# One attention slot per chunk from the tenth chunk on, and another order of the work in layer-1 steps

### Which function is being tuned?

```python
for t in range(S):
    state = alpha[:, :, t, :, None] * state + np.einsum('bhd,bhe->bhde', k[:, :, t], v[:, :, t])
    y[:, :, t] = np.einsum('bhd,bhde->bhe', q[:, :, t], state)
x = y.transpose(0, 2, 1, 3).reshape(3072, 384)
# layer 1                                  # layer 2
h = x @ w_in                               h = x @ w_in
g = h if h >= 1, 0 if h <= -1,             g = h * np.cos(h)
    else (h + 1) ** 2 / 4
x = g @ w_out                              out = g @ w_out
```

### What does the change do?

From chunk 9 (`MERGED`) on, one slot holds keys times values of the chunk before, scores times values and queries times states of the chunk before that, and the scores of the new chunk. Keys times values of these chunks go to the free columns of the banks of y (`Z_BANK`). The masked scores get two buffers, the transposed queries and the decays of a half three. `w_raw` gets two buffers instead of three. In a step of layer 1 ScalarE splits the weights ahead of the attention's copies, and does the splits of x and the guards behind the gate's split; VectorE makes the weight's low part ahead of the gate's and the low part of x behind it. `pe_scores(FIRST)` moves between the first two hidden blocks.

```diff
-RAWS = 3
+RAWS = 2
...
-EASY = 2 * FIRST
-STARTS = {g: 3 * (g - FIRST) - 2 if g < EASY else 3 * FIRST - 2 + 4 * (g - EASY) for g in range(FIRST, CHUNKS)}
-SLOT_A = {s: g for g, s in STARTS.items() if g > FIRST}
-SLOT_B = {s + 2: g for g, s in STARTS.items()}
-SLOT_C = {s + (3 if g < EASY else 4): g for g, s in STARTS.items()}
-SPLIT_X = {s + 4: g // 2 for s, g in SLOT_C.items() if g % 2 == 1}
+MERGED = 2 * FIRST + 1
+EDGES = (15, 18, 22)
+
+
+def first_step(g):
+    if g <= MERGED:
+        return 3 * (g - FIRST) - 2
+    after = g - MERGED - 1
+    return EDGES[after] if after < len(EDGES) else 25 + 4 * (after - len(EDGES))
+
+
+def state_step(g):
+    if g < MERGED:
+        return first_step(g) + 3
+    step = first_step(g + 1) + (3 if first_step(g + 2) - first_step(g + 1) >= 4 else 2)
+    return step + (step % FT == 1)
+
+
+def mask_step(g):
+    step = first_step(g) + 2
+    return step + (step % FT == 1 and g > MERGED)
+
+
+def y_step(g):
+    return first_step(g) + 3 if g < MERGED else first_step(g + 2)
+
+
+LATER = range(FIRST + 1, CHUNKS)
+SLOT_A = {first_step(g): g for g in LATER}
+SLOT_B = {first_step(g) + 2: g for g in range(FIRST, MERGED)}
+SLOT_KV = {first_step(g + 1): g for g in range(MERGED, CHUNKS)}
+SLOT_Y = {y_step(g): g for g in range(FIRST, CHUNKS)}
+STEP_MASK = {mask_step(g): g for g in LATER}
+STEP_STATE = {state_step(g): g for g in range(FIRST, CHUNKS)}
+STEP_V = {first_step(g) + 3 if g < MERGED else y_step(g) + 1: g for g in range(FIRST, CHUNKS)}
+PREP_X = {first_step(g) - (2 if g <= MERGED + 1 else 3): g for g in LATER if g > FIRST + 1}
+PREP_P = {first_step(g) - (1 if g <= MERGED + 1 else 2): g for g in LATER}
+SPLIT_X = {s + 4: g // 2 for s, g in SLOT_Y.items() if g % 2 == 1}
...
+        def kv_at(g, c):
+            return (X_BANK + c, 0) if g < MERGED else (Z_BANK + c, PAIRS * SUB)
...
             elif g > FIRST:
...
+            elif g > MERGED:
+                pe.wait_ge(sem["am"], g)
+                pe.wait_ge(sem["kt"], g)
...
             pe.wait_ge(sem[f"lv{m}"], 16 * (g // 2 + 1))
+            if g >= MERGED:
+                pe.wait_ge(sem["ye"], g - 1)
+                pe.wait_ge(sem["s0"], states_added(g - 1))
+                pe.wait_ge(sem["s1"], states_carried(g - 1))
...
             dve.wait_ge(sem["kv"], g + 1)
+            if g >= MERGED:
+                dve.wait_ge(sem["ye"], g)
...
         def pe_mlp(pe, s, slots=None, flag=None):
             pe_h(pe, s, 0)
+            if slots is not None:
+                pe_scores(pe, FIRST)
             pe_h(pe, s, 1)
...
                 act_ramp(act, s, m)
-                if m in SPLIT_X:
-                    act_x_hi(act, s, SPLIT_X[m])
                 if evacuated(m) is not None:
                     act_evac1(act, s, evacuated(m))
-                if urgent is not None:
-                    urgent(act, m)
                 if m + EARLY_W < FT:
                     act_w_hi(act, s, m + EARLY_W)
                 if m >= STEPS - FT + 3:
                     act_w_hi(act, s, FT + m - (STEPS - FT + 3))
+                if urgent is not None:
+                    urgent(act, m)
+                act_g_hi(act, s, m)
+                if m in SPLIT_X:
+                    act_x_hi(act, s, SPLIT_X[m])
                 if later is not None:
                     later(act, m)
-                act_g_hi(act, s, m)
...
                 dve_gate(dve, s, m)
-                if m in SPLIT_X:
-                    dve_x_lo(dve, s, SPLIT_X[m])
                 if evacuated(m) is not None:
                     dve_evac1(dve, s, evacuated(m))
                 if urgent is not None:
                     urgent(dve, m)
-                dve_g_lo(dve, s, m)
                 if m + EARLY_W < FT:
                     w_lo(dve, s, m + EARLY_W)
+                dve_g_lo(dve, s, m)
                 if m >= STEPS - FT + 3:
                     w_lo(dve, s, FT + m - (STEPS - FT + 3))
+                if m in SPLIT_X:
+                    dve_x_lo(dve, s, SPLIT_X[m])
...
-                if m + EARLY_W + 2 < FT:
-                    sp_load_w(sp, sem, m + EARLY_W + 2)
+                if m + EARLY_W + 1 < FT:
+                    sp_load_w(sp, sem, m + EARLY_W + 1)
...
         def act_later(act, m):
-            if m + 2 in SLOT_A:
-                for i in range(GUARDS):
-                    act_guard(act, SLOT_A[m + 2], i)
+            if m in PREP_X:
+                act_guard(act, PREP_X[m], 0)
+            if m in PREP_P and PREP_P[m] > FIRST + 1:
+                act_guard(act, PREP_P[m], 1)
...
         def pe_slots(pe, n):
-            if n in SLOT_C:
-                pe_qs(pe, SLOT_C[n])
+            if n in SLOT_KV:
+                pe_kv(pe, SLOT_KV[n])
+            if n in SLOT_Y:
+                if SLOT_Y[n] >= MERGED:
+                    pe_av(pe, SLOT_Y[n])
+                pe_qs(pe, SLOT_Y[n])
             if n in SLOT_A:
                 pe_scores(pe, SLOT_A[n])
             if n in SLOT_B:
                 pe_kv(pe, SLOT_B[n])
                 pe_av(pe, SLOT_B[n])
```

More of the change, by code:

```diff
@@ L90, in build @@
         raw_sb = sb("raw_sb", [ROWS, 2, RAW_COLS])
-        qi_sb = sb("qi_sb", [ROWS, 2, PAIRS, 2, QI])
+        qi_sb = sb("qi_sb", [ROWS, 3, PAIRS, 2, QI])
         kx_sb = sb("kx_sb", [ROWS, 2, K_COLS])
@@ L98, in build @@
         one_sb = sb("one_sb", [P, 1])
-        t_sb = sb("t_sb", [ROWS, 2, PAIRS, 2])
-        am_sb = sb("am_sb", [P, 2, PAIRS, SUB])
+        t_sb = sb("t_sb", [ROWS, 3, PAIRS, 2])
+        am_sb = sb("am_sb", [P, 2, 2, PAIRS, SUB])
         kt_sb = sb("kt_sb", [P, 2, PAIRS, D])
@@ L105, in build @@
         xr_sb = sb("xr_sb", [P, KT, 2 * CHUNK])
-        junk = sb("junk", [ROWS, T_COLS + 2 * K_COLS], BF16)
+        junk = sb("junk", [ROWS, PAIRS * 2 * (SUB - 1)], BF16)
         g_part = sb("g_part", [ROWS, GUARDS + 1, CHUNKS])
-        y_square = sb("y_square", [ROWS, CHUNKS])
         ok_sb = sb("ok_sb", [ROWS, (GUARDS + 1) * CHUNKS + 1])
@@ L114, in build @@
         ps = ctx.enter_context(nc.psum_tensor("ps", [P, 8, 512], F32))
-        shared = """wld0 wld1 wld2 whi wlo1 wlo2 h ar ss gm gh gl o ob ohi olo x1st x2st
+        shared = """wld0 wld1 whi wlo1 wlo2 h ar ss gm gh gl o ob ohi olo x1st x2st
             xin xhi xlo x2in0 x2in1 h2 tu rd fr sn oev outst0 outst1""".split()
@@ L137, in build, with kv_bank @@
         score_banks = ps[:, X_BANK:X_BANK + 2, 0:PAIRS * QI].rearrange("q h (p n) -> q h p n", p=PAIRS)
-        def kv_bank(c):
-            return ps[0:ROWS, X_BANK + c, 0:PAIRS * D].rearrange("r (p e) -> r p e", p=PAIRS)
+        def kv_at(g, c):
+            return (X_BANK + c, 0) if g < MERGED else (Z_BANK + c, PAIRS * SUB)
+        def kv_bank(g, c):
+            bank, col = kv_at(g, c)
+            return ps[0:ROWS, bank, col:col + PAIRS * D].rearrange("r (p e) -> r p e", p=PAIRS)
+        y_square = st_sb[:, 0, 0, 0:CHUNKS]
         pick_sb = o_hl[0:ROWS, :, :, :].rearrange("q l k t -> q (l k t)")[:, 0:3 * 96]
@@ L271, in dve_prep_x @@
             dve.reciprocal(pat_sb[:, 1, 0::SUB], dec_sb[:, 0, 0::SUB]).then_inc(sem["rc"], 1)
-            dve.tensor_tensor(t_sb[:, m, :, :].rearrange("r p c -> r (p c)"), decay_first(m), dec_sb[:, 0, 0::SUB],
+            dve.tensor_tensor(t_sb[:, g % 3, :, :].rearrange("r p c -> r (p c)"), decay_first(m), dec_sb[:, 0, 0::SUB],
                               ALU.mult).then_inc(sem["tt"], 1)
@@ L284, in dve_prep_p @@
             dve.wait_ge(sem["ps"], g + 1)
-            if g >= 2:
-                dve.wait_ge(sem["y"], g - 1)
+            if g >= 3:
+                dve.wait_ge(sem["y"], g - 2)
             q = q_raw(m).rearrange("r (p c n) -> r p c n", p=PAIRS, c=2)
-            dve.tensor_tensor(qi_sb[:, m, :, :, 0:SUB], q, dec_sb[:, 1, :].rearrange("r (p c n) -> r p c n", p=PAIRS, c=2),
+            dve.tensor_tensor(qi_sb[:, g % 3, :, :, 0:SUB], q, dec_sb[:, 1, :].rearrange("r (p c n) -> r p c n", p=PAIRS, c=2),
                               ALU.mult).then_inc(sem["qi"], 1)
@@ L296, in act_guard @@
             later = decays(m)[:, 0:K_COLS].rearrange("r (i n) -> r i n", n=SUB)[:, :, 1:]
-            room = junk[:, 0:PAIRS * 2 * (SUB - 1)].rearrange("r (i n) -> r i n", n=SUB - 1)
+            room = junk[:, :].rearrange("r (i n) -> r i n", n=SUB - 1)
             act.activation(room, later, ACT.Relu, bias=(LOW, HIGH)[i][0:ROWS], scale=(-1.0, 1.0)[i],
@@ L304, in pe_scores @@
             pe.wait_ge(sem["qi"], g + 1)
-            if g < 2:
+            if g < 3:
                 pe.wait_ge(sem["id_set"], g + 1)
@@ L309, in pe_scores @@
                 pe.wait_ge(sem["u0"], decayed(g))
-            elif g > FIRST:
+            elif FIRST < g <= MERGED:
                 pe.wait_ge(sem["s0"], states_added(g - 1))
                 pe.wait_ge(sem["s1"], states_carried(g - 1))
+            elif g > MERGED:
+                pe.wait_ge(sem["am"], g)
+                pe.wait_ge(sem["kt"], g)
             for p in range(PAIRS):
@@ L318, in pe_scores @@
```

(79 more changed lines are left out.)

### What did one profiled run look like?

The page is one execution under the profiler, slowest core; times in us unless marked ns, Lnnn a source line. Parts: engine busy times, 40 slices in busy tenths (PEclk is TensorE's granted clock), DMA queues, the critical chain, the costliest instruction groups (busy, mean ns, idle before and its releaser), DMA issues.

```text
span 904.7 us, 16040 instructions
## 1 busy us (share of the span) xinstructions
PE 879.2 (97%) x6520; PEld 716.2 (79%) x6520; DVE 606.8 (67%) x991; ACT 414.4 (46%) x738; POOL 0.8 (0%) x10
## 2 busy tenths in 40 slices
PE   8889999999999999999999999999999999999997
PEld 7667777787788787788888888888888888888886
DVE  8688777777767777774577775656555565656563
ACT  4545443434444334443454644544544544544543
POOL 0000000000000000000000000000000000000000
PEclk9899999999999999999999999999999999999999
DMA  7536223233212413211252400201101001000001
GB/s 221 174 116 184 84 76 135 61 90 139 79 48 75 148 55 109 83 37 33 70 211 88 166 27 7 99 0 32 74 1 70 36 1 71 36 1 0 36 1 38
DMA packets 31199, 68.10 MB, mean 75 GB/s; under 512 B 3216, under 2 KB 14736, under 8 KB 29584
## 3 DMA queue, kind: packets, MB, share of 16 engines
q1 hardware_dynamic: 30848, 66.97, 22.6%
q10 hardware_dynamic: 272, 0.05, 0.0%
HBM read 48.92 MB, written 18.09 MB: 74 GB/s over the span
## 4 chain that ended last, share of the span: by engine, by line
PE 87%; DVE 7%; ACT 2%; issue 2%; DMA 0%; SPq 0%; ACTq 0%; DVEq 0%
PE ps L463 41%; PE ps L500 40%; PE ps L317 2%; PE ps L393 1%; PE ps L346 1%; DVE h_sb L514 1%; DVE w_hl L455 1%; PE ps L378 1%; PE ps L222 1%; DVE dec_sb L282 1%; DVE g_hl L530 1%; ACT a_sb L510 1%; ACT g_hl L526 1%; DVE dec_sb L268 1%; DVE g_sb L519 1%
## 5 line engine op out<-in xcount | busy, mean ns | idle before, releaser
L463 PE MATMUL ps<-x_hl,w_hl 128*128 128x512 f32 x1728 | 427.8, 392 | 12.6 <-ACT a_sb L510 12.5
L500 PE MATMUL ps<-g_hl,w_hl 128*128 128x512 f32 x1728 | 427.6, 392 | 0.3
L463 PEld LDWEIGHTS ps<-x_hl,w_hl 128*128 128x128 f32 x1728 | 323.6, 188 | 87.4 <-issue 11.4
L500 PEld LDWEIGHTS ps<-g_hl,w_hl 128*128 128x128 f32 x1728 | 321.3, 188 | 70.0 <-issue 0.8
L526 ACT ACTIVATE g_hl<-g_sb 128x512 fp32r<-128x512 f32 x192 | 120.4, 627 | 176.2 <-DVE g_sb L519 171.8
L530 DVE TENSOR_TENSOR g_hl<-g_sb,g_hl 128x512 fp32r<-128x512 f32 x192 | 131.9, 687 | 92.7 <-ACT g_hl L526 92.6
L543 DVE TENSOR_SCALAR a_sb<-h_sb 128x512 f32<-128x512 f32 x96 | 40.9, 426 | 140.2 <-ACT h_sb L537 140.2
L537 ACT ACTIVATE h_sb<-ps,bias 128x512 f32<-128x512 f32 x96 | 66.0, 688 | 120.6 <-PE ps L463 120.6
L551 ACT ACTIVATE h_sb<-a_sb 128x512 f32<-128x512 f32 x96 | 60.7, 633 | 66.2 <-DVE a_sb L546 66.2
L514 DVE SCALAR_TENSOR_TENSOR h_sb<-a_sb 128x512 f32<-128x512 f32 x96 | 65.9, 687 | 21.9 <-ACT a_sb L510 21.9
L510 ACT ACTIVATE a_sb<-ps,bias 128x512 f32<-128x512 f32 x96 | 65.1, 678 | 32.4 <-PE ps L463 32.3
(11 more groups left out here) (57 smaller groups left out, 301.1 us busy)
## 6 DMA issues: line engine op xcount, KB each, us to landing
w_raw<-w SPq DMA_DIRECT2D x32, 384.0 KB, 3.1
raw_sb<-raw SPq DMA_DIRECT2D x24, 448.0 KB, 3.9
x_dram<-o_hl SPq DMA_DIRECT2D x6, 1536.0 KB, 5.6
x_hl<-x_dram SPq DMA_DIRECT2D x6, 1536.0 KB, 6.4
v_sb<-v_in SPq DMA_DIRECT2D x24, 256.0 KB, 3.0
raw_sb<-raw SPq DMA_DIRECT2D x24, 228.4 KB, 2.8
out<-o_hl SPq DMA_DIRECT2D x18, 256.0 KB, 2.1
x_dram<-y_sb SPq DMA_DIRECT2D x40, 96.0 KB, 2.1
```

Source lines behind the costliest of these rows:

```text
L463: mm = pe.matmul(ps[:, bank, :], w_hl[:, j, a, k * P:(k + 1) * P], x_hl[:, slot, c, k, :], start=k == 0 and i == 0, stop=k == KT - 1 and i ...
L500: mm = pe.matmul(ps[:, O_BANK + k, :], w_hl[:, j, a, DM + k * P:DM + (k + 1) * P], g_hl[:, m % 3, c, :], start=j == 0 and i == 0, stop=j = ...
```

### How fast was the old version?

| what | value |
|---|---|
| time, median of 3 runs (lowest, highest) | 904.45 us (904.06, 905.91) |
| time of the profiled execution | 906.44 us, its span 904.7 us |
| TensorE matmuls busy | 879.2 us, 97% of the span |
| VectorE busy | 606.8 us, 67% |
| ScalarE busy | 414.4 us, 46% |
| large matmuls of layers 1 and 2, `pe_h` (L463) and `pe_o` (L500) | 1728 each, 427.8 and 427.6 us |
| `pe_scores` (L317) | 768 matmuls, 24.8 us |
| chain that ended last | 87% PE, 7% DVE, 2% ACT, 2% issue |
| TensorE busy in 60 to 100 us, 300 to 340 us, 600 to 700 us | 34.53 of 40, 39.58 of 40, 100.00 of 100 |
| granted TensorE clock, mean | 0.993 of full speed |

### What happened to the run time?

Change in run time: -0.59%.

The changed kernel takes 898.71 us (median of 15 runs, 895.56 to 902.83) against 904.19 us before in the same runs: a ratio of 0.9941, 95% interval 0.9925 to 0.9957, so 5.5 us faster. 895 us had been predicted, with a range of 889 to 902. The profiled execution took 900.65 us, its span 898.8 us.

A forecast was written before the change was run, and what follows sets the result against it. TensorE was taken to bound layer 1, where the change acts. From 904.5 us, 4 for the merged slots, 5 for the activation waits and 0.5 for the first scores came off: 895 us, range 889 to 902.

The forecast's parts named there:

- The order: Layer 1, mostly first tile: moving the weight's split into ScalarE's and VectorE's waits takes back 5 of TensorE's 12.5 us.
- The merge's net: Layer 1 from chunk 9: all 128 small matmuls in one slot save 4 us net.
- the removed switch: Layer 1 slots: one idle switch per chunk goes, 15 chunks at 0.35 us, about 5 us saved.
- the wait that comes back: Inside a merged slot: queries times states wait for the end of scores times values, giving back perhaps 1 us.
- The term of the first scores: Start of layer 1: moving the first scores behind the first hidden block saves a further 0.5 us or so.
- The other side: Layer 1: two raw weight buffers make ScalarE wait ahead of the gate, some ten 1 us waits, near 906 us; slower 0.08.

### Why was the prediction right, and which of its terms were not?

The measured 5.5 us of gain have one main cause, the new order of ScalarE's and VectorE's work inside a layer-1 step. Given to the kernel before alone, it made it 7.9 us faster (904.79 to 896.94 us); taken out of the changed kernel, it cost 8.2 us (898.71 to 906.93). The rest of the change adds two terms that nearly cancel: merged slots with their schedule and buffers take 3.1 us (896.94 with the order alone, 893.88 with the slots too), and the fifth chunk's scores behind the first hidden block cost 4.8 us (893.88 to 898.71). These steps lead from one kernel to the next, so their sum has to come out. What tests it is the changed kernel with the old order: 904.8 - 3.1 + 4.8 = 906.5 us, against 906.93 measured.

The granted clock differs between the kernels, and the medians hold that too. At a mean clock of 0.993 the kernel before took 906.5 us (mean of 4 runs), with the new order alone 899.3 (one run), with merged slots as well 893.8 (3 runs), and the changed kernel 896.4 (3 runs). By these few runs, at the same clock, the order is worth some 7 us, the merge some 5.5 and the scores cost some 2.6, in all 10.1 us of gain against the 9.5 forecast. That only 5.5 were measured goes with the clock, on average 0.990 in the changed kernel and 0.994 in the kernel before.

- **The order was right in mechanism and too small.** The forecast took back 5 of the 12.5 us that TensorE waits for the first activation of a step; alone it was worth 7.9. Two savings add up in one step of the first tile. ScalarE's split of a weight (0.84 us) no longer stands between the attention's copies and the next activation, and VectorE's low part (0.95 us), now made while VectorE waited for ScalarE, no longer delays the next mask. In the step at 61 us the wait is 1.88 us with the old order and 0.35 us with the new, the rest of the change the same: the mask starts 0.80 us earlier against the hidden block, and from the copy to the activation it is 0.73 us less. Over layer 1 and without its first two waits TensorE waited 10.7 us before and 6.4 with the order alone; with the merged schedule as well it was 10.7 in the old order and 4.0 in the new.
- **The merge's net was near, its parts were not.** The forecast put the removed switch at 0.35 us in each of 15 chunks and the wait that comes back at 1 us in all, 4 us net; the slots with their schedule gave 3.1 us. In the trace a chunk's slots cost 2.94 us before and some 2.74 us after, in 13 full slots: 2.7 us. Some 2.4 us more came from waits for the first activation, which this term did not hold, so that the net is near is in part luck. In a merged slot queries times states stand directly behind scores times values and wait for their last result. With the new scores between the two, a slot costs 0.31 us less, 4.0 us for 13 slots, and the kernel took 895.79 us, 2.9 less. So the wait takes 3 to 4 us of what the merge could give, not 1, and a removed switch is worth some 0.5 us (an estimate: 2.94 us for two slots less 2.43 for a merged one without the wait). The Trainium skill, TensorE: Matmul & The Clock Gate, "Step-by-step: what each phase is for", says that a matmul's drain is hidden behind the next one, because the sequencer does not wait for it. By that, a wait for a result lays the drain bare, and the trace agrees in kind: 0.24 us of idle time at that place, none with other work between. How much of the 0.24 us is the drain no run here shows.
- **The term of the first scores had the wrong sign.** This is the one step that failed outright: "Moving the first scores behind the first hidden block is worth a further 0.5 us or so". The scores do take less time there (1.00 against 1.77 us, the latter at half clock), but VectorE's mask and ScalarE's copy and two guards, which still stand ahead of the first activation, depend on them. TensorE waited 3.59 us for that activation (0.93 before), and then ran the second and third hidden blocks at half clock, 4.18 us each against 2.3. The first hidden block also waited 0.67 us for the split of x, a time in which the scores had run before. With the scores put back alone the kernel took 893.88 instead of 898.71 us. I had looked at TensorE's order and not at the two lists behind it.
- **The other side did not come.** Two raw weight buffers instead of three were to make ScalarE wait, for 906 us in all. ScalarE's waits for raw weights did grow, from 2.3 us in one to 5.5 us in three. Two of the three in the changed kernel's timeline (the third, of 2.21 us, is at 449 us):

```profile
87.81 0.85 ACT L497 ACTIVATE w_hl<-w_raw 128x768 fp32r<-128x768 f32 x1 [2.17 <-DMA w_raw<-w]
...
93.03 0.85 ACT L497 ACTIVATE w_hl<-w_raw 128x768 fp32r<-128x768 f32 x1 [1.08 <-DMA w_raw<-w]
```

  They lie in time that ScalarE had to spare: TensorE's wait at the end of this stretch, at 98.65 us, is 1.29 us, and with three buffers (the kernel before with the new order alone) the block ahead of it is stretched by the same 1.45 us. The count of buffers was not run by itself, so what it costs stays open.

That the time fell inside the range is in part luck, because the errors opposed each other: 2.9 us too little for the order, 0.9 too much for the merge, and 5.3 us on the wrong side for the scores. The clock, which took some 4 us of the gain, was no term of the forecast.

### What carries over to other kernels?

In a list that an engine works through in order, put work that depends on nothing new into the time ahead of a wait, and behind the result that the bounding engine needs: that alone gave 7.9 us here, without a single operation less. When work of the bounding engine is moved, follow each consumer on the other engines to what it stands ahead of; moving 32 scores cost 4.8 us through a mask, a copy and two guards, and the half clock behind the wait. When slots are merged, keep other work between a product and the product that waits for its end: 0.31 us per slot here.

### What did the runs show of the hardware?

- **An idle stretch of 3.6 us was followed by half clock, which cost up to as much again.** In the three profiled kernels with the scores behind the first hidden block, TensorE waited 3.6 us, and the granted clock was half from 42.9 to 43.6 us on, for some 10 us in two of them and 3.4 us in one. In the changed kernel the two blocks behind the wait and their slot took 3.9 us longer than with the scores put back (5.05 + 7.42 against 3.18 + 5.38 us from start to start); where the half clock was short, one block took 3.63 instead of 2.3 us. The Trainium skill, TensorE: Matmul & The Clock Gate, "What's actually happening", says that half clock is the default state and activity releases it; that the clock fell during these waits agrees.
- **Where the clock falls differs, and the whole time shows it.** In the three profiles with the scores ahead of the first hidden block (the kernel before, the same with the new order alone, the changed kernel with the scores put back) the half clock came at 34.5 to 35.9 us for 6.8 us, on the end of the small matmuls ahead of layer 1 and on the first hidden block, and the second and third hidden blocks ran at full clock. In all three it began ahead of the scores, so their place is not what made it begin there. The three with the scores behind had 6.8 us of half clock from some 12 us on instead; why is open. Over all runs the mean clock was 0.989 to 0.990 in the three kernels with the scores behind (33 runs) and 0.994 to 0.997 in the three others (28 runs), and the 15 runs of the changed kernel go from 902.83 us at 0.985 to 896.14 at 0.995.
- **Each slot of small matmuls costs a switch beyond its first idle time.** The first weight load waits 0.35 us in every slot of layer 1 at full clock, merged or not; a merged slot without an inner wait costs 2.43 us (2.29 and 0.14 in the block behind it) against 2.94 for two, so some 0.5 us for one switch. The Trainium skill, TensorEngine Tiling (Array Packing), "Key Properties", says that a change of the tiling mode drains TensorE; the 0.35 us of idle time where 128-row blocks give way to 64-row ones agrees in kind.
